# Another order of the first stage on every engine, in a fused attention and mixture kernel

**Profile.** The page is one execution under the profiler, slowest core; times in us unless marked ns, Lnnn a source line. Parts: engine busy times, 40 slices in busy tenths (PEclk is TensorE's granted clock), DMA queues, the critical chain, the costliest instruction groups (busy, mean ns, idle before and its releaser), DMA issues.

```text
span 502.3 us, 12318 instructions
## 1 busy us (share of the span) xinstructions
PE 467.0 (93%) x5502; PEld 346.9 (69%) x5502; DVE 279.1 (56%) x532; ACT 139.2 (28%) x255; POOL 41.2 (8%) x41
## 2 busy tenths in 40 slices
PE   7857769999999999999999999999999989999972
PEld 6857757767777678776787767877677868543541
DVE  4454424765568656676556765647465565651223
ACT  2544322323323233332333323223122211010012
POOL 2152420000000000000000000000000000000000
PEclk9998879999999999999999999999999999999988
DMA  8875612311222113220222202220001969999998
GB/s 339 342 272 194 227 61 95 96 41 57 94 97 96 27 69 95 95 95 13 86 96 95 95 6 92 95 84 3 1 1 52 427 250 391 422 394 425 425 370 283
DMA packets 19748, 81.59 MB, mean 162 GB/s; under 512 B 1648, under 2 KB 7920, under 8 KB 14064
## 3 DMA queue, kind: packets, MB, share of 16 engines
q1 hardware_dynamic: 19696, 80.81, 42.7%
HBM read 74.51 MB, written 6.29 MB: 161 GB/s over the span
## 4 chain that ended last, share of the span: by engine, by line
PE 81%; DMA 6%; DVE 5%; ACT 4%; POOL 2%; issue 1%; DVEq 0%; SPq 0%; ACTq 0%
PE h_ps L264 52%; DMA unit<-w 5%; PE lpu_ps L278 5%; PE o_ps L245 4%; PE lpu_ps L298 3%; PE sx_ps L222 3%; PE h_ps L830 2%; PE pt_ps L231 2%; PE sx_ps L298 2%; ACT wh L407 2%; PE h_ps L888 1%; POOL wl L458 1%; PE pt_ps L830 1%; ACT pt L378 1%; PE lpu_ps L286 1%
## 5 line engine op out<-in xcount | busy, mean ns | idle before, releaser
L464 DVE SCALAR_TENSOR_TENSOR gT<-gT,h_ps 128x512 f32<-128x512 f32 (+1 forms) x108 | 66.6, 617 | 113.3 <-ACT gT L368 112.6
L264 PE MATMUL h_ps<-x_odd,wh 128*128 128x512 f32 x384 | 126.8, 399 | 0.0
L368 ACT ACTIVATE gT<-h_ps 128x512 f32<-128x512 f32 (+1 forms) x108 | 58.6, 542 | 196.2 <-PE h_ps L264 196.1
L264 PEld LDWEIGHTS h_ps<-x_odd,wh 128*128 128x128 f32 x384 | 72.1, 188 | 20.6 <-issue 3.4
L264 PE MATMUL h_ps<-x_even,wh 128*128 128x512 f32 x256 | 85.0, 400 | 0.0
L264 PE MATMUL h_ps<-x_odd,wl 128*128 128x512 f32 x192 | 74.9, 390 | 0.0
L264 PE MATMUL h_ps<-x_short,wh 128*128 128x256 f32 x256 | 57.7, 314 | 16.0 <-POOL wl L458 13.3
L264 PEld LDWEIGHTS h_ps<-x_short,wh 128*128 128x128 f32 x256 | 46.2, 213 | 21.7 <-POOL wl L458 13.9
L474 DVE STREAM_TRANSPOSE gB<-gT 128x512 f32<-128x512 f32 x80 | 56.7, 709 | 2.2 <-issue 0.3
L264 PEld LDWEIGHTS h_ps<-x_even,wh 128*128 128x128 f32 x256 | 48.1, 188 | 13.4 <-issue 2.2
L721 POOL TENSOR_TENSOR sc<-sc,row_stats 128x512 f32<-128x512 f32 x24 | 25.1, 1045 | 312.2 <-DVE row_stats L448 312.2
(11 more groups left out here) (144 smaller groups left out, 504.3 us busy)
## 6 DMA issues: line engine op xcount, KB each, us to landing
unit<-w SPq DMA_DIRECT2D x32, 1024.0 KB, 11.7
qk_sb<-qk SPq DMA_DIRECT2D x24, 640.0 KB, 4.2
v_sb<-v SPq DMA_DIRECT2D x24, 512.0 KB, 5.4
w_stage<-w_in SPq DMA_DIRECT2D x4, 1024.0 KB, 9.1
wot<-w_outT SPq DMA_DIRECT2D x4, 1024.0 KB, 9.3
unit<-w_out SPq DMA_DIRECT2D x4, 1024.0 KB, 6.5
out<-unit SPq DMA_DIRECT2D x4, 1024.0 KB, 7.5
out<-unit SPq DMA_DIRECT2D x2, 512.0 KB, 5.3
```

Source lines behind the costliest of these rows:

```text
L264: last = nc.tensor.matmul(h_ps[k % 2][:, 0:TOKS[b]], w[:, n, kc, q * 128:(q + 1) * 128], x[:, lo, kc, 0:TOKS[b]], start=(kc == 0 and w is ...
L368: nc.scalar.activation(gt_of(b, k), h_ps[k % 2][:, 0:TOKS[b]], ACT.Tanh, scale=0.5).then_inc(tanh_done, 1)
L464: nc.vector.scalar_tensor_tensor(out=gt_of(b, k), in0=gt_of(b, k), scalar=1.0, in1=h_ps[k % 2][:, 0:TOKS[b]], op0=ALU.add, op1=ALU.mult).t ...
```

**Old kernel.**

| | before |
|---|---|
| median of 3 runs | 503.58 us (502.88 to 504.43) |
| profiled execution, its own time | 504.1 us |
| its span | 502.3 us |
| mean granted TensorE clock | 0.977 |
| TensorE busy | 467.0 us (93%) |
| VectorE, ScalarE, GpSimd busy | 279.1, 139.2, 41.2 us |
| HBM traffic | 161 GB/s over the span |

**Computes.**

```python
# attention, chunk c of 32 queries, 56 keys (8 of memory) at most
scores = scale * q_c @ k_full.T
a = exp(scores - max); a = a / (sum(a) + 1e-9)
out[chunk] = a @ v_full
# dense layer: x is [3072, 512], w_in [512, 2048], w_out [2048, 512]
h = x @ w_in
g = h * (1.0 / (1.0 + np.exp(-h)))
x2 = g @ w_out
# soft mixture
logits = x2 @ phi            # [3072, 32]
d = softmax(logits, axis=0)  # over the tokens
slots = d.T @ x2             # then experts w1, w2 on 32 slots
out = softmax(logits, axis=1) @ slot_out
```

**Patch.** The high parts of w_in are cast at other places of ScalarE's list; the low part 0 moves from VectorE to GpSimd; the two halves of the copy of the transposed probabilities of units 0 and 1 go to ScalarE and VectorE, one each, and each counts the semaphore by one; the scores of unit 2 are computed ahead of the values of unit 0; the constant matmuls become fewer (2, 6, 20, 8, 8 become 2, 2, 10, 3, 4); the third and fourth load of the transposed w_out are issued ahead of the load of unit 6's queries and keys.

```diff
--- before.py
+++ after.py
@@ -38,8 +38,8 @@
 NG = NT * QT // 512
 KEEP_AT = [0, 4, 8, 12, 16, 20, 2]
 GT_RING = 6
-W_NEXT = {2: 2, 3: 3, 6: 4, 7: 5, 10: 6, 11: 7}
-W_LOW_BEFORE = {3: (2, 3), 4: (4, 5), 5: (6, 7)}
+W_NEXT = {1: 3, 4: 4, 5: 5, 8: 6, 9: 7}
+W_LOW_BEFORE = {2: (0,), 3: (2, 3), 4: (4, 5), 5: (6, 7)}
 
 
 def values_at(b, n):
@@ -226,7 +226,7 @@
         def pe_probs_T(pe, u):
             pe.wait_ge(p_done, u + 1)
             if u:
-                pe.wait_ge(pt_done, u)
+                pe.wait_ge(pt_done, 2 * u)
             for j in range(4):
                 last = nc.tensor.transpose(pt_ps[:, j * 128:(j + 1) * 128],
                                            sc[:, u % SB, 2 * j:2 * j + 2, :].rearrange("p c k -> p (c k)"), ident[:])
@@ -234,7 +234,7 @@
 
         def pe_values(pe, u):
             pe.wait_ge(v_in[u % V_RING], 16 * (u // V_RING + 1))
-            pe.wait_ge(pt_done, u + 1)
+            pe.wait_ge(pt_done, 2 * u + 2)
             if u:
                 pe.wait_ge(x_done, u)
             for t in range(2):
@@ -253,9 +253,8 @@
                 pe.wait_ge(x_done, FIRST[b + 1])
             if b == 0 and q == 0:
                 if n == 0:
-                    pe.wait_ge(wl_first, 2)
-                else:
-                    pe.wait_ge(wl_done, 2 * n)
+                    pe.wait_ge(wl_first, 1)
+                pe.wait_ge(wl_done, 2 * n + 1)
             if c >= 2:
                 pe.wait_ge(g_done, c - 1)
             x = x_of(b)
@@ -367,16 +366,21 @@
                 act.wait_ge(gb_done, NCH + r - GT_RING + 1)
             nc.scalar.activation(gt_of(b, k), h_ps[k % 2][:, 0:TOKS[b]], ACT.Tanh, scale=0.5).then_inc(tanh_done, 1)
 
+        def pt_half(eng, copy, u, c):
+
+            eng.wait_ge(p_tr, u + 1)
+            if u:
+                eng.wait_ge(o_mm, u)
+            else:
+                eng.wait_ge(pt_zero, 1)
+            half = slice(64 * c, 64 * c + 64)
+            copy(pt[half, :, c * CHUNK:(c + 1) * CHUNK],
+                 pt_ps[half, :].rearrange("p (j q) -> p j q", q=CHUNK)).then_inc(pt_done, 1)
+
         def act_pt(act, u):
-            act.wait_ge(p_tr, u + 1)
-            if u:
-                act.wait_ge(o_mm, u)
-            else:
-                act.wait_ge(pt_zero, 1)
-            for c in range(2):
-                half = slice(64 * c, 64 * c + 64)
-                last = nc.scalar.copy(pt[half, :, c * CHUNK:(c + 1) * CHUNK], pt_ps[half, :].rearrange("p (j q) -> p j q", q=CHUNK))
-            last.then_inc(pt_done, 1)
+            pt_half(act, nc.scalar.copy, u, 0)
+            if u >= UNITS[0]:
+                pt_half(act, nc.scalar.copy, u, 1)
 
         def act_exp(act, u):
             act.wait_ge(sc_done, u + 1)
@@ -671,9 +675,9 @@
             load_wot(0)
             load_wot(1)
             load_v(5)
-            load_qk(6)
             load_wot(2)
             load_wot(3)
+            load_qk(6)
             load_v(6)
             for u in range(7, NUN):
                 load_qk(u)
@@ -726,12 +730,13 @@
             act_exp(act, 0)
             act_exp(act, 1)
             act_pt(act, 0)
+            act_wh(act, 0)
             act_x(act, 0)
-            act_wh(act, 0)
             act_pt(act, 1)
             act_wh(act, 1)
             act_x(act, 1)
             act_exp(act, 2)
+            act_wh(act, 2)
             for b in range(NB):
                 act_block(act, b)
             act_dispatch(act, LAST)
@@ -758,13 +763,14 @@
             dve_scores(dve, 1)
             dve_sums(dve, 0)
             dve_sums(dve, 1)
+            pt_half(dve, nc.vector.tensor_copy, 0, 1)
+            dve_scores(dve, 2)
             dve_x(dve, 0)
-            low_part(nc.vector, dve, 0, wl_first)
+            pt_half(dve, nc.vector.tensor_copy, 1, 1)
             nc.vector.memset(negmax[:, 1:2], -NEG)
             nc.vector.memset(total[:], 0.0)
             low_part(nc.vector, dve, 1, wl_first)
             dve_x(dve, 1)
-            dve_scores(dve, 2)
             dve_sums(dve, 2)
             for b in range(NB):
                 dve_block(dve, b)
@@ -832,16 +838,16 @@
             pe.wait_ge(const_set, 5)
             keep_busy(2, h_ps[0])
             pe_scores(pe, 0)
-            keep_busy(6, h_ps[0])
+            keep_busy(2, h_ps[0])
             pe_scores(pe, 1)
-            keep_busy(20, h_ps[0])
+            keep_busy(10, h_ps[0])
             pe_probs_T(pe, 0)
-            keep_busy(8, h_ps[0])
+            pe_scores(pe, 2)
+            pe_probs_T(pe, 1)
             pe_values(pe, 0)
-            pe_probs_T(pe, 1)
-            keep_busy(8, h_ps[0])
+            keep_busy(3, h_ps[0])
             pe_values(pe, 1)
-            pe_scores(pe, 2)
+            keep_busy(4, h_ps[0])
             for b in range(NB):
                 pe_block(pe, b)
             keep_busy(6, pt_ps)
```

**Outcome.** Faster: a run takes 3.6% less time than it did.

The changed kernel takes 485.76 us (median of 4 runs, 484.98 to 487.45), the kernel before 504.0 us (median of 4 runs, 502.88 to 504.49). The ratio is 0.9636, with a 95% interval of 0.962 to 0.9652: 18.2 us less. Forecast were 482.7 us, in a range from 479 to 489.

A forecast was written before the change was run, and what follows sets the result against it. TensorE sets the first block's pace but is stopped by weights not rounded in time. Savings 13.3 + 6.9 + 2.2 + 1.0 less 2.5 of new waits give 20.9 us, so 482.7 us, range 479 to 489.

The forecast's parts named there:

- The three waits for the low part: First block, before rows 4, 8 and 12: TensorE's waits for GpSimd's low part go, 13.3 us in all.
- The lowered clock behind the waits: First block, 24 matmuls after each wait: the low granted clock after idle time costs about 6.9 us, which goes too.
- New waits: First block, chain from scores to scaled probabilities: 0.5 to 1 us of new waits in each of three groups, 2.5 us lost.
- The beginning: Ahead of the first block: halved copies, second transposes not waiting for filler, one low part off VectorE; 2.2 us saved.
- unit 2's probabilities: Inside the first block: TensorE's 1.1 us wait for the first probabilities; 1 us estimated saved.
- The halved copies: At the beginning: probability copies, 1.18 us on ScalarE alone, are halved over two engines; part of the 2.2 us.
- Fewer fillers: Fewer fillers leave gaps of 1 to 3 us, which may lower the clock for a moment; no separate size.
- The way that was held strongest against the gain: First block: thinned fillers and earlier casts leave TensorE at half clock, transposed w_out late; 506 us, chance of slower 0.01.
- The loads of the transposed w_out: Within the strongest contrary case: the transposed w_out arrives late, helping take back everything, 506 us.

**Why the prediction was right, and which terms were off.**

The main cause of the 18.2 us: in the kernel before, the rounding of w_in to its high part stood too late in ScalarE's list in the first block, so GpSimd could not finish the low part in time, and TensorE stood still three times. GpSimd itself had waited for those casts, as its row in the kernel before shows (20 to 75 us):

```profile
POOL wl L458 <- ACT wh L407: 23.3, 6, 7.2
```

Moving these casts two rows forward (the forecast said one to two), and nothing else, took the kernel from 504.0 to 488.0 us. Everything else in the change, alone, gave 2.3 us (501.67 us), and 16.0 + 2.3 is the whole.

- **The three waits for the low part, forecast to go with 13.3 us.** Right. TensorE waits no more for GpSimd in that block. The rounding of each quarter now ends ahead of the row that needs it.
- **The lowered clock behind the waits, forecast with 6.9 us.** Right in kind, a little large. The forecast set 2.9 us for 24 matmuls against 5.34, 4.63 and 5.49 us, which comes to 6.8 and not 6.9 us, and with the 3.14 us that they take at the full clock to 6.0 us. Measured: with the idle times of the kernel before filled by constant matmuls, and the weights as late as ever, it took 497.79 instead of 504.02 us, so 6.2 us. The granted clock was 0.52 from 35 to 40 us in the kernel before, and 1.00 when TensorE was kept busy. A third of the gain of the change is clock, which no count of waits shows.
- **New waits, forecast with 2.5 us.** They measure 3.2 us: three of about 1 us. Forecast was that the scaled probabilities would come late; what comes late is the gate product of row 3, 7 and 11, behind the sums on VectorE. It is the same chain from the scores, one step earlier. With the casts alone: 13.3 + 6.2 - 3.2 = 16.3 us, against 16.0 measured. With the scores of the first block one row earlier the waits vanished and the kernel took 482.47 us.
- **The beginning, forecast with 2.2 us, and 1.0 for unit 2's probabilities.** This is the step that was off most, in its size and in its reasons: 2.3 us in place of 3.2. That the number came near is in part luck.
  - The wait of 1.1 us for unit 2's probabilities inside the first block did go. But the forecast did not see what it costs to compute these scores ahead of the values of unit 0: they wait up to 2.2 us for their load, which stands behind 1 MB of w_in, and hold the values up. With the scores back in their old place the kernel takes 485.58 us, so the move gains nothing. With that load ahead of w_in the first block starts at 20.1 us; the 484.63 us measured are within the noise of 485.76.
  - The halved copies, named as a cause, give nothing that can be measured: both halves back on ScalarE, the kernel takes 486.22 us, against 485.76.
  - The one move whose return cost time was that of the first low part to GpSimd. Back on VectorE it costs 3.5 us by the ratios (489.71 us), part of it a lower clock. But it was put back into the new order, where VectorE's half of the copy and the values of unit 1 stand behind it, and 3.5 us is more than the whole beginning gives.
  - How the 2.3 us divide is therefore open. The low part on VectorE with both copy halves on ScalarE was not run, and neither were the earlier transposes and the fewer calls of filler alone.
- **Fewer fillers, forecast to lower the clock for a moment.** Right. Two gaps of 1.3 and 2.2 us, with 0.66 us of work between them, went with a granted clock of 0.50 from 15 to 20 us in one execution and a first block at 23.2 us; another execution of the same beginning kept 1.00 and started at 21.3 us. More filler brought nothing that can be measured (486.5 us); without the ten calls the kernel took 488.53 us, 2.4 us more by the ratios. The way that was held strongest against the gain, a half clock through much of the first block, did not come: from 24 to 60 us the granted clock is 1.00 in the changed kernel, and 0.86 before.
- **The loads of the transposed w_out.** The forecast feared them late. They are not: in either order the kernel takes the same (485.01 us in the old one).

Forecast less measured is 20.9 - 18.2 = 2.7 us (the forecast started from 503.6 us, and with all its runs the kernel before takes 504.0): 0.9 from the beginning, 0.7 from the clock, 0.7 from the new waits; the remaining 0.4 us is within what runs differ by. Behind the first block the work takes 417 to 420 us in every profiled execution, so a block that ends earlier ends the kernel earlier by as much.

What stays open is why one profiled execution of this beginning loses the clock and another does not. Its two gaps differ from one execution to the next. In four kernels TensorE's list up to the first block is that of the changed kernel:

| changed in it | two gaps, us | granted clock, 15 to 20 us |
|---|---|---|
| the old order of the w_outT loads | 0.61, 1.49 | 1.00 |
| the casts in their old places | 0.74, 1.57 | 1.00 |
| scores of the first block a row earlier | 1.31, 1.87 | 0.75 |
| nothing (the changed kernel) | 1.31, 2.17 | 0.50 |

The same 20 constant matmuls ahead of the first gap took 3.19 and 3.08 us in the first two and 2.50 us in the last two, so they left a shorter gap there. Why they took longer no run shows. The longer first gap is not enough alone: with the load of unit 2 put first, it is 1.33 us, no wait for the load follows it, and the clock stays at 1.00.

**What to carry to other kernels.**

When one engine prepares weights that another consumes, look in the timeline for the first engine of the chain, here ScalarE's cast: the wait is booked on GpSimd, but GpSimd itself had waited 23.3 us for the casts, and moving the casts adds no work. Price an idle time of TensorE as the wait plus the slow matmuls behind it; filling the gap with constant matmuls is a cheap experiment that separates the two. Once the large waits are gone, the next chain of the same block shows up at once: here two more moves (scores a row earlier, one load put first) gave another 4.7 us, to 481.03 us.

**What the runs showed of the hardware.**

- The clock is granted by what TensorE has been doing: after idle times of 4.37, 4.36 and 4.56 us it stood at 0.50, that is 1.2 of 2.4 GHz, and 51 constant matmul calls in three places, 11.5 us of useless work, made the kernel 6.2 us faster.
- The Trainium skill, TensorE: Matmul & The Clock Gate, section "HAM oscillation", describes the same pattern for a kernel that waits for DMA: each wait lets the clock fall and the next tile starts slow. Here the wait was for another engine's arithmetic, and the trace agrees. In the changed kernel two shorter gaps close together were enough in one execution (0.50 from 15 to 20 us) and not in another.
- GpSimd takes 2.35 us for the subtraction of 128x1024 elements that VectorE does in 1.22 us. The Trainium skill, GPSIMD Engine Reference, in its opening part, puts the ratio at about two for such arithmetic, and the trace agrees; in this case's order of work the slower engine, idle at that time, was still the better place: with the subtraction back on VectorE the kernel took 489.71 us instead of 485.76.
- A 640 KB load of queries and keys took 8.4 us from issue to landing when 1 MB of w_in and a load of values had been issued just ahead of it, at 0.8 to 1.0 of the DMA engines' time, and 4.2 us in the median of all 24.
